# Moving weight blocks, row scales and turned tiles within the lead of an attention and MLP kernel

**Trace summary.** How to read it: one execution, slowest core, us unless ns; L and a number is a source line. 1 busy time by engine, 2 the same in 40 slices (tenths; PEclk the granted TensorE clock), 3 DMA queues, 4 the chain that set the end, 5 groups by cost and what they waited for, 6 DMA issues and landing times.

```text
span 1060.2 us, 20632 instructions
## 1 busy us (share of the span) xinstructions
PE 1039.2 (98%) x6676; PEld 977.0 (92%) x6676; DVE 710.3 (67%) x1542; ACT 658.8 (62%) x1478; POOL 541.1 (51%) x594
## 2 busy tenths in 40 slices
PE   5999999999999999999999999999999999999998
PEld 4768999999999999999999999989888888889887
DVE  6986877877877877877746444765676656655553
ACT  5988777778777778877754433465556334543333
POOL 5997667568667668667536654168880101000000
PEclk9999999999999999999999999999999999999999
DMA  8553443442543442542224344444455444454411
GB/s 195 141 140 74 118 112 94 119 114 80 132 118 89 118 118 76 131 121 77 81 60 110 91 144 148 134 158 161 169 189 179 121 110 120 120 178 119 120 50 60
DMA packets 126350, 126.92 MB, mean 120 GB/s; under 512 B 12080, under 2 KB 92464, under 8 KB 126000
## 3 DMA queue, kind: packets, MB, share of 16 engines
q1 hardware_dynamic: 125968, 122.07, 41.4%
q10 hardware_dynamic: 288, 3.67, 0.9%
HBM read 106.30 MB, written 19.40 MB: 119 GB/s over the span
## 4 chain that ended last, share of the span: by engine, by line
PE 92%; ACT 3%; DVE 2%; issue 2%; POOL 1%; DMA 0%; SPq 0%; DVEq 0%; POOLq 0%; ACTq 0%
PE ps L835 87%; PE ps L879 4%; PE ps L892 1%; POOL prob L710 1%; ACT WG L1224 0%; DMA qk_st<-qk_t 0%; ACT h_gate L1387 0%; DVE Cb L1837 0%; ACT pt_hi L1196 0%; ACT L1241 0%; ACT L1387 0%; DVE h_val L1790 0%; DVE prob L1633 0%; ACT prob L1241 0%; DVE pt_lo L1573 0%
## 5 line engine op out<-in xcount | busy, mean ns | idle before, releaser
L835 PE MATMUL ps<-x_hi,WG 128*128 128x288 f32 x1536 | 322.0, 296 | 0.3 <-issue 0.2
L835 PEld LDWEIGHTS ps<-x_hi,WG 128*128 128x128 f32 x1536 | 250.6, 188 | 1.8 <-issue 1.0
L835 PE MATMUL ps<-x_lo,WG 128*128 128x288 f32 x768 | 226.2, 295 | 0.0
L835 PE MATMUL ps<-XC,WC 128*128 128x384 f32 x1008 | 202.1, 336 | 0.3 <-DVE Cb L1837 0.3
L835 PEld LDWEIGHTS ps<-XC,WC 128*128 128x128 f32 x1008 | 180.3, 188 | 15.2 <-issue 0.7
L673 POOL TENSOR_TENSOR WG<-stage,WG 128x512 fp32r<-128x512 f32 x96 | 124.7, 1317 | 91.2 <-ACT WG L1224 91.2
L835 PE MATMUL ps<-wo,G_hi 128*128 128x512 f32 x540 | 168.0, 392 | 0.0
L835 PE MATMUL ps<-h_hi,WO 128*128 128x288 f32 x768 | 164.8, 298 | 0.3 <-DVE Y L1810 0.2
L835 PEld LDWEIGHTS ps<-x_lo,WG 128*128 128x128 f32 x768 | 144.3, 188 | 0.5
L1837 DVE TENSOR_TENSOR Cb<-ps,Cb 128x384 f32<-128x384 f32 x168 | 89.1, 554 | 80.7 <-PE ps L835 79.2
L835 PEld LDWEIGHTS ps<-h_hi,WO 128*128 128x128 f32 x768 | 126.3, 188 | 1.5 <-DVE Y L1810 1.0
(11 more groups left out here) (143 smaller groups left out, 2053.6 us busy)
## 6 DMA issues: line engine op xcount, KB each, us to landing
WC<-w_in_parts SPq DMA_DIRECT2D x112, 256.0 KB, 2.7
stage<-w_out SPq DMA_DIRECT2D x64, 256.0 KB, 2.9
qk_st<-qk_t SPq DMA_DIRECT2D x54, 288.0 KB, 4.4
stage<-w_gate SPq DMA_DIRECT2D x48, 256.0 KB, 3.5
stage<-w_val SPq DMA_DIRECT2D x48, 256.0 KB, 2.9
w_in_parts<-WC SPq DMA_DIRECT2D x42, 256.0 KB, 2.0
qn_st<-q_n SPq DMA_DIRECT2D x16, 256.0 KB, 3.3
w_in_parts<-WC ACTq DMA_DIRECT2D x2, 1792.0 KB, 7.2
```

The source lines that it names most:

```text
L835: return pe.matmul(o, l, r, start=start, stop=stop, skip_group_check=True)
```

**Starting point.**

| what | value |
|---|---|
| median of 3 runs | 1063.5 us (1062.13 to 1063.52) |
| the profiled execution | 1061.97 us, span 1060.2 us |
| TensorE busy | 1039.2 us, 98% |
| VectorE busy | 710.3 us, 67% |
| ScalarE busy | 658.8 us, 62% |
| GpSimd busy | 541.1 us, 51% |
| chain that ended last | TensorE 92%, ScalarE 3%, VectorE 2%, issue 2%, GpSimd 1% |

**Computes.**

```python
def _attn_ref(q, k, v, M_prev, z_prev, beta):   # B, H, S, D = 4, 8, 576, 64
    scores = scale * np.matmul(q, k.transpose(0, 1, 3, 2))
    scores = np.where(causal, -1000000000.0, scores)
    scores = scores - scores.max(-1, keepdims=True)
    a = np.exp(scores)
    a /= a.sum(-1, keepdims=True) + 1e-09
    local = np.matmul(a, v)
    q_p = phi(q)                                # where(x > 0, x, exp(x) - 1) + 1
    mem_ret = np.einsum('bhsd,bhde->bhse', q_p, M_prev)
    mem_norm = np.einsum('bhsd,bhd->bhs', q_p, z_prev)[..., None] + 1e-06
    g = 1.0 / (1.0 + np.exp(-beta))[None, :, None, None]
    return g * mem_ret / mem_norm + (1 - g) * local

def _moe_ref(x, w_gate, w_val, w_out):          # 2304 x 512, 512 x 1536, 1536 x 512
    return sigmoid(x @ w_gate) * (x @ w_val) @ w_out

def _moe2_ref(x, w_in, w_out):                  # 2304 x 512, 512 x 2048, 2048 x 512
    h = x @ w_in
    return (h * np.clip(h + 3.0, 0.0, 6.0) / 6.0) @ w_out
```

**Change tried.** Weight blocks 0 to 3 are now prepared in the odd steps of pairs 0 to 3, and blocks 4 and 5 in pair 4: their high parts in its even and its odd step, their low parts both at the end of its odd step. Stage loads move with them: blocks 7 and 8 are loaded at the lead's end. On VectorE the row scales of the even head stand ahead of the norm in every pair of the lead (in pair 0 they stood in the odd step), and `phi_gates` stands in the even step of every pair. In pair 0 GpSimd scales rows ahead of cutting k, the clearing of `m_hl` stands before `phi_by_z`, and TensorE turns two more tiles ahead of the next head's first scores.

```diff
--- before.py
+++ after.py
@@ -312,8 +312,8 @@
             return 4 * n + 1 + ("E1", "E4", "O0", "O1").index(piece)
 
         def first_block(n, p):
-            k = 2 * n + p - 2
-            return k if 0 <= k < GV else None
+            k, even = divmod(2 * n + p - 1, 2)
+            return k if not even and 0 <= k < FIRST else None
 
         def qk_home(u):
             return qk_first if isinstance(u, int) and u % 2 and u < 2 * FIRST + 2 else qk_st
@@ -547,6 +547,9 @@
                 k = first_block(n, p - 1)
                 if k is not None:
                     stage_block(0, 0, k + NST)
+                if n == FIRST and p == 1:
+                    for k in (GV + 1, GV + 2):
+                        stage_block(0, 0, k)
 
             load_qk(0)
             sp.dma_start(beta_b[:, :], beta.partition_broadcast(P)).then_inc(ld_beta, DMA)
@@ -729,19 +732,18 @@
                     cut_k(n, 1)
                     if turn:
                         scaled_by_rows(u, 1)
+                    else:
+                        for j in two:
+                            pool.memset(m_hl[j][:, :].bitcast(F32), 0.0).then_inc(m_zero, 1)
                     phi_by_z(n)
-                elif n == 0:
-                    cut_k(n + 1, 0)
-                    scaled_by_rows(u, 0)
                 else:
                     scaled_by_rows(u, 0)
                     cut_k(n + 1, 0)
                 block()
-                if (n, p) == (0, 0):
-                    for j in two:
-                        pool.memset(m_hl[j][:, :].bitcast(F32), 0.0).then_inc(m_zero, 1)
                 if n == FIRST and p == 1:
                     cut_v(n, 0)
+                    for k in (GV - 2, GV - 1):
+                        low_w(0, k)
 
             def step(n, p, old, turn, scoring, r, b, q, cut):
                 if turn:
@@ -1042,11 +1044,11 @@
                     turn_phi(n, 1, None)
                     turned_tile(1)
                     scores(n, p, 4)
-                    if n in (0, FIRST):
+                    if n == FIRST:
                         scores(n + p, o, 0)
                     turned_tile(2)
                     turned_tile(3)
-                    if n not in (0, FIRST):
+                    if n != FIRST:
                         scores(n + p, o, 0)
                     turned_tile(4)
                     if n == FIRST:
@@ -1274,7 +1276,8 @@
                         high_w(0, k)
 
                 if p == 0:
-                    block()
+                    if n == FIRST:
+                        high_w(0, GV - 2)
                     cut_q(n, 1)
                     exp_tile(n, p, 0)
                     second_tail(n, p)
@@ -1295,10 +1298,13 @@
                         move_tile(n - 1, 1, QT - 1)
                     exp_tile(n, p, 0)
                     second_tail(n, p)
-                    block()
+                    if old:
+                        block()
                     exp_tile(n, p, 1)
                     cut_q(n + 1, 0)
                     odd_chunks(2 * n + 1, 0)
+                    if not old:
+                        block()
                     exp_tile(n, p, 2)
                     move_phi(n, 0)
                     move_tile(n, 0, 0)
@@ -1317,6 +1323,7 @@
                     cut_q(n + 1, 0)
                     odd_chunks(2 * n + 1, 0)
                     exp_tile(n, p, 2)
+                    high_w(0, GV - 1)
                     move_hi(n, p, "phi", 0, None)
                     move_hi(n, p, "head", 0, None)
                     move_hi(n, p, "phi", 1, None)
@@ -1684,16 +1691,13 @@
                     mask_tile(n, 1, 0)
                     if n == 0:
                         mask_tile(n, 1, 1)
+                    row_scales(n, 1)
                     phi_norms(n)
-                    if n >= 1:
-                        row_scales(n, 1)
                     phi_inverses(n)
+                    phi_gates(n)
                 elif n < FIRST:
                     if n >= 1:
                         mask_tile(n, p, 1)
-                    phi_gates(n)
-                    if n == 0:
-                        row_scales(n, p)
                     phi_scaled(n)
                     mask_tile(n, p, 2)
                     low_q(n + 1, 0)
```

**Forecast.** GpSimd was taken to set the lead's pace, the other engines close behind. 1.2 us off each of pairs 1 to 3 and 0.9 off the last summed to 4.5 us; 3.2 kept, giving 1060.5 us, range 1058.3 to 1063.0 us.

**Outcome.** About level: a run takes 0.2% less time than it did.

The changed kernel takes 1060.02 us in the median (1059.6 to 1062.38, 9 runs), the kernel before 1063.03 us (1061.31 to 1063.52, 9 runs, the first three among them). The ratio is 0.998, with a 95% interval of 0.9971 to 0.9988, so the gain is clear of the noise and small: 2.1 us by the ratio, 3.0 us by the two medians. The profiled execution has a span of 1057.9 us, against 1060.2 us before: 2.3 us less.

The account below looks back on a forecast made before the run.

Parts of the forecast that it names:

- The even step: Lead, pairs 1 to 3: scaling can start about 65.7 instead of 66.90 us, 1.2 us off each pair.
- Changing one of the two would give little.: Lead's even step: only removing the weight block, or only putting row scales ahead of the norm, would give little.
- What the other engines take back: Lead: VectorE and TensorE, both nearly full, take back a part of the 4.5 us; 3.2 us kept.
- upper sum: Lead: 1.2 us off each of pairs 1 to 3 and about 0.9 us off the last pair, 4.5 us.
- the next limit: Lead: TensorE, busy 9.80 of 10 us, part of it pipeline latency, is a second limit a little further down.
- The last pair: Last pair of the lead, whose even step had no block: about 0.9 us off.
- The late blocks: Lead's end: two blocks cost GpSimd about 2.5 us, against 2.77 us idle before scaling at 93.36 us; counted as nothing.
- The first pair: First pair of the lead: scales come earlier, but one block is added to a busy GpSimd; counted as nothing.

**Why the prediction was right, and where it was not.**

**The time.** The prediction was 1060.5 us, in a range of 1058.3 to 1063.0 us, with faster by over 0.2% as the likeliest outcome. Measured were 1060.02 us against 1063.03 us, ratio 0.998 (0.9971 to 0.9988): faster, and just about at that 0.2%, with the interval on both sides of it. Two close copies of the changed kernel, one with the reordering inside the first pair put back and one with a single ScalarE operation moved, were 2.3 and 2.1 us faster than 27 runs of the kernel before. So the 3.0 us between the two medians is at the upper end, and the forecast gain of 3.2 us was somewhat too large.

**The main cause.** The lead is the stretch of the first five pairs of heads, ahead of the MLPs. In pairs 1 to 3 of the lead, VectorE's row scales no longer wait for the norm, nor for a weight block on GpSimd, and the small product of the gates comes early enough for the scaling of phi to get in between GpSimd's operations. The time between the starts of row scaling on GpSimd across an even step of pair 3 fell from 7.22 to 6.16 us. Two of the three parts were each taken out of the change, and each time the gain was gone. With row scales and gates moved and the blocks left in place (the first pair too) the kernel took 1062.05 us, no different from before. The whole change with only the gates put back took 1064.92 us, slower than before and 4.9 us over the changed kernel's 1060.02 us. The third part, the row scales ahead of the norm, was not taken out by itself, so that it is needed is read from a trace: with the blocks moved alone the kernel took 1061.76 us, no different from before, and in its even step of 6.89 us GpSimd stood idle 1.63 us for row scales that came behind the norm. Moved alone, the row scales made the kernel slower, 1065.59 us.

**The even step.** The prediction said that scaling could start 1.2 us earlier once the block is out and the row scales stand first. In pair 3 the step got 1.06 us shorter, in pairs 1 and 2 0.96 and 1.08 us. The mechanism was right: the wait ahead of the row scales is now for ScalarE's last exponential. It wasn't complete. The block did not only take GpSimd's time; it also held VectorE's row scales up, whose first operation took 0.50 us with the block beside it and 0.16 us with the blocks moved alone.

**"Changing one of the two would give little."** This was said of the block in the even step and of the norm ahead of the row scales. It holds for the blocks (0.4 us in the medians). For the row scales this step failed: alone they cost 3.4 us. The prediction left out that the order on VectorE decides against which operation of GpSimd the scaling of phi runs; it took 1.83 us there instead of 1.18 us, the low part of q 1.39 us instead of 0.76 us. It did not speak of the move of the gates at all, which decided between a gain and a loss.

**What the other engines take back.** The prediction's upper sum was 4.5 us, of which it kept 3.2 us, because VectorE and TensorE would take back the rest. The trace gives 2.29 us up to the first MLP product: 2.2 us were lost and not 1.3 us, 1.1 us of it in the last pair alone. That the time came out so close is in part luck. Pairs 1 to 3 gave 1.18, 0.77 and 0.78 us (17.21 to 16.03, 16.76 to 15.99 and 16.75 to 15.97 us). The even steps gave about what was forecast. The odd steps took back 0.3 us in pairs 2 and 3 (9.53 to 9.81 us in pair 3): on GpSimd the low part of k takes 1.81 us instead of 1.41 us while VectorE makes the low part of q (1.19 us instead of 0.76 us), and GpSimd then idles 0.73 us instead of 0.24 us, because the low part of k that stands ahead of it now holds the first of the three row scale operations and not the last; its row scaling gets 0.6 us shorter. On GpSimd's own account it was thus VectorE against GpSimd that took it back. TensorE showed less busy time from 60 to 70 us, 9.57 instead of 9.80 us, but that doesn't rule it out as the next limit: the scaling that ends the even step now waits, by way of the row scales, for ScalarE's last exponential, whose input comes from TensorE. No run isolated that.

**The last pair.** It was to give 0.9 us and is the mis-sized term of the sum: from the start of its first row scaling to the first MLP product it gave nothing and cost 0.17 us (76.43 to 91.30 us is 14.87 us, 73.97 to 89.01 us is 15.04 us). Its even step got 0.64 us shorter (6.89 to 6.25 us), but from the start of scaling to the first MLP product it is 8.79 us instead of 7.98 us. With ScalarE's part of the last block moved behind the last exponential this was 8.58 us, so about 0.2 us of the 0.8 us is that block. The rest was not isolated by a run, but the traces show what the end of the pair waits for. Before, TensorE stood waiting in the last step for GpSimd's low part of k:

```profile
89.31 0.30 PE L835 MATMUL ps<-k_hi,q_s 128*128 128x128 f32 x1 [1.61 <-POOL k_lo L658]
```

In the changed kernel that wait is 0.57 us, and behind it TensorE waits for one of VectorE's masks:

```profile
88.58 0.35 PE L837 MATMUL ps<-k_hi,q_s 128*128 128x256 f32 x1 [0.68 <-DVE nmax L1640]
```

Counted from the pair's first row scaling, VectorE starts the scaling of phi after 7.76 us before and after 7.93 us in the changed kernel, with the norm now behind the row scales instead of ahead of them. So VectorE's work, which the end now waits for, was not moved forward, and a row scaling that starts 0.64 us earlier in this pair brought nothing; this is a reading of two traces, not of an experiment. The prediction priced the pair by GpSimd's start alone.

**The late blocks.** They were counted as nothing, and that held: they end 1.44 us ahead of the next scaling, and the whole 2.29 us at the first MLP product is found again in the span (2.3 us).

**The first pair.** It was counted as nothing. The traces have the scaling of pair 1 at 25.98 us against 25.71 us before, and at 26.29 and 26.62 us in two other kernels with the same first pair. In the changed kernel's trace TensorE's granted clock was 0.56 from 15 to 20 us and 0.80 from 20 to 26 us, where it was 1.00 in the traces of the kernel before and of those two others, so that start is no clean comparison. With the reordering inside this pair put back the kernel took 1059.87 us, as fast as the changed one.

**What one engine does to the other.** The traces show it in three kinds of operation. Row scales of five elements a row took 1.37 us on VectorE and ended with GpSimd's block, 0.17 us with no block there. The scaling of phi took between 0.82 and 1.83 us. GpSimd's last scaling took 0.58 or 1.14 us. The Trainium skill, page "SBUF — State Buffer", section "Who interferes with whom", says that VectorE and GpSimd share a pair of ports as an exclusive lock, held for a whole instruction, and that VectorE takes part in a two-port mode, or with two inputs in SBUF against a GpSimd instruction that reads SBUF. The trace agrees on the products with two inputs (1.83 us against 0.82 us) and on the reduction of the norm, with one input: 0.81 us while GpSimd scales rows, 0.82 us beside the block before the change, and 0.82 us with GpSimd idle in the last pair. The first operation of the row scales has one input and is hit all the same; no row shows in which mode it runs. The same section says that whoever issues first gets the pair. The trace agrees in the changed kernel (1.04 us, and GpSimd's 1.14 us behind it). Two traces do not. With the gates put back, the scaling of phi was issued at 69.11 us and GpSimd's operation of 69.59 us still went first, undelayed at 0.66 us. With row scales and gates moved and the blocks left in place, the row scales were issued at 65.96 us and GpSimd's block of 66.02 us went first. There the measurement decides.

**What to carry to other kernels.**

Where VectorE and GpSimd are both nearly full (9.20 and 9.27 of 10 us here), an order on VectorE isn't free even if it adds no new wait: look, in the timeline, at which GpSimd operation each VectorE operation with two inputs will meet, and compare its duration with an undisturbed one. A tiny operation that meets a long one of GpSimd can take as long as that one (1.37 us here, for five elements a row). Parts of such a change can't be priced one by one: here the blocks alone were worth nothing and the row scales alone cost 3.4 us, and the gain came only when both were moved and the gates with them. An earlier start on one engine is worth only what the end of the stage waits for: in the last pair GpSimd's scaling started 0.64 us earlier and nothing of it arrived.

**What the runs showed of the hardware that was not expected.**

An operation of VectorE can be held through a running operation of GpSimd and through the next one as well. The same scaling of phi (128 x 640 elements) took 0.82 us when GpSimd was idle at its issue, and 1.04 us when it was issued 0.34 us ahead of GpSimd's next operation and went before it. It took 1.82 us when it was issued 0.48 us ahead of GpSimd's next one, 0.08 us behind the start of the running one, and went after it. So being issued earlier than the next operation does not decide it. A row scale operation issued 0.06 us ahead of a weight block also went after it and took 1.37 us. Moving one small product, which shifts this meeting, came to 5.1 us at the first MLP product over the four pairs (89.01 to 94.14 us). Why GpSimd's next operation went first in these two cases was not shown.
